# The first load of the second token pass is issued ahead of the last stores of the first pass

## What was changed

`first_again(1, 0, 0)`, the load of unit 32's `ehl` from the kept form, is issued before the last three transfers of the first pass. `keep_second(UNITS - 1, ...)`, the store of unit 31's `fhl`, is issued after the `ehl` load of unit 33 and before the `fhl` load of unit 32. The waits inside each of these functions are as they were.

```diff
+            first_again(1, 0, 0)
             keep_first(UNITS - 1, E - 1, UE - 1)
             second_weights(UNITS - 1, E - 1, UE - 1)
             keep_second(UNITS - 2, E - 1, UE - 2)
-            keep_second(UNITS - 1, E - 1, UE - 1)
             for p in range(1, PASSES):
                 for s in range(UE):
-                    first_again(p, 0, s)
+                    if p > 1 or s:
+                        first_again(p, 0, s)
+                    if p == 1 and s == 1:
+                        keep_second(UNITS - 1, E - 1, UE - 1)
                     if s:
                         second_again(p, 0, s - 1)
```

## The program it belongs to

```python
def _moe2_ref(x, w_gate, w1, w2):
    logits = x @ w_gate
    logits = logits - logits.max()
    P = np.exp(logits)
    for _ in range(8):
        P /= P.sum(1, keepdims=True) + 1e-09
        P /= P.sum(0, keepdims=True) + 1e-09
        P *= N / E
    out = np.zeros((N, D), dtype=np.float32)
    for e in range(E):
        h = np.maximum(x @ w1[e], 0.0)
        out += P[:, e:e + 1] * (h @ w2[e])
    return out.astype(np.float32)
```

## Where the time went without the edit

| what | value |
|---|---|
| median of 3 runs | 2045.03 us (2042.49 to 2045.41) |
| the profiled execution: its own time, its span | 2042.6 us, 2040.9 us |
| TensorE busy | 2019.8 us, 99% of the span |
| VectorE, ScalarE, GpSimd busy | 63%, 31%, 31% |
| TensorE in the chain that ended last | 96% |
| `ehl` loads from the kept form, 1792 KB each, median to landing | 7.3 us |
| `ehl` stores to the kept form, 1792 KB each, median to landing | 6.7 us |
| `fw` loads, 512 KB each, median to landing | 4.3 us |
| issue of unit 31's `ehl` store, of its `fw` load | 1001.09 us, 1008.40 us |
| ScalarE's split for unit 31's `fhl` begins | 1019.59 us |
| VectorE's last split of the second pass's token operands ends | 1025.90 us |

### Profiler output for the unedited kernel

How to read it: one execution, slowest core, us unless ns; L and a number is a source line. 1 busy time by engine, 2 the same in 40 slices (tenths; PEclk the granted TensorE clock), 3 DMA queues, 4 the chain that set the end, 5 groups by cost and what they waited for, 6 DMA issues and landing times.

```text
span 2040.9 us, 34208 instructions
## 1 busy us (share of the span) xinstructions
PE 2019.8 (99%) x11800; PEld 1857.6 (91%) x11800; DVE 1290.1 (63%) x2700; ACT 629.9 (31%) x1443; POOL 626.8 (31%) x923
## 2 busy tenths in 40 slices
PE   8999999999999999999979999999999999999999
PEld 6999999999988999899879999999989998998998
DVE  8877768756586556555645655655666565565565
ACT  7665656545333233233311111111121111111111
POOL 5545545565576666768520000000000000000000
PEclk9999999999999999999989999999999999999999
DMA  5544534223566676766664555555456555545452
GB/s 152 134 108 123 129 101 123 78 74 88 185 249 248 261 251 246 270 239 257 222 250 178 196 181 189 179 196 186 173 202 209 187 184 191 190 174 200 176 186 109
DMA packets 119709, 371.13 MB, mean 182 GB/s; under 512 B 27968, under 2 KB 61248, under 8 KB 95040
## 3 DMA queue, kind: packets, MB, share of 16 engines
q1 hardware_dynamic: 119328, 369.64, 52.6%
q10 hardware_dynamic: 288, 0.30, 0.0%
HBM read 272.91 MB, written 96.99 MB: 181 GB/s over the span
## 4 chain that ended last, share of the span: by engine, by line
PE 96%; DVE 2%; ACT 1%; DMA 0%; issue 0%; POOL 0%; SPq 0%; ACTq 0%; DVEq 0%; POOLq 0%
PE bank L1015 38%; PE bank L955 34%; PE bank L888 10%; PE bank L895 10%; PE bank L879 1%; PE bank L841 1%; PE bank L853 1%; DMA ehl<-kept 0%; DVE prob L1359 0%; PE bank L861 0%; PE bank L811 0%; PE bank L837 0%; ACT prob L1097 0%; POOL fhl L773 0%; PE bank L1035 0%
## 5 line engine op out<-in xcount | busy, mean ns | idle before, releaser
L955 PE MATMUL bank<-xh,ehl 128*128 128x384 f32 x2688 | 702.2, 336 | 10.8 <-DMA ehl<-kept 10.8
L1015 PE MATMUL bank<-fhl,gh 128*128 128x512 f32 x2304 | 712.1, 390 | 0.4 <-DVE z_sb L1523 0.4
L1532 DVE SCALAR_TENSOR_TENSOR z_sb<-bank,gate,z_sb 128x512 f32<-128x512 f32 x540 | 404.5, 749 | 254.2 <-PE bank L1015 254.2
L1015 PEld LDWEIGHTS bank<-fhl,gh 128*128 128x128 f32 x2304 | 430.5, 188 | 86.3 <-DVE z_sb L1523 0.6
L955 PEld LDWEIGHTS bank<-xh,ehl 128*128 128x128 f32 x2688 | 488.7, 188 | 15.3 <-issue 11.7
L955 PE MATMUL bank<-xl,ehl 128*128 128x384 f32 x1344 | 450.6, 335 | 0.0
L1015 PE MATMUL bank<-fhl,gl 128*128 128x512 f32 x1152 | 450.1, 391 | 0.0
L1081 ACT ACTIVATE p<-bank 128x384 f32<-128x384 f32 x96 | 47.2, 492 | 743.8 <-PE bank L955 743.8
L1015 PEld LDWEIGHTS bank<-fhl,gl 128*128 128x128 f32 x1152 | 216.2, 188 | 45.3
L955 PEld LDWEIGHTS bank<-xl,ehl 128*128 128x128 f32 x1344 | 253.1, 188 | 3.6
L1484 DVE SCALAR_TENSOR_TENSOR gl<-bank,gh 128x384 fp32r<-128x384 f32 x384 | 204.2, 553 | 62.3 <-ACT gh L1215 51.3
(11 more groups left out here) (122 smaller groups left out, 2195.7 us busy)
## 6 DMA issues: line engine op xcount, KB each, us to landing
ehl<-kept SPq DMA_DIRECT2D x64, 1792.0 KB, 7.3
fhl<-kept SPq DMA_DIRECT2D x64, 1024.0 KB, 4.8
kept<-ehl SPq DMA_DIRECT2D x32, 1792.0 KB, 6.7
kept<-fhl SPq DMA_DIRECT2D x32, 1024.0 KB, 6.1
stage<-in_moe_w_in_dram SPq DMA_DIRECT2D x64, 256.0 KB, 2.9
stage<-in_moe_w_out_dram SPq DMA_DIRECT2D x64, 256.0 KB, 2.7
fw<-in_moe_w_dram SPq DMA_DIRECT2D x32, 512.0 KB, 4.3
ew<-in_moe_w_dram SPq DMA_DIRECT2D x32, 256.0 KB, 2.8
```

Source lines behind the costliest of these rows:

```text
L955: done = pe.matmul(ps, w[r][:, a, kc, :], x[:, b, kc, :], start=(first and kc == 0 and w is eh and x is xh), stop=(kc == 1 and w is el), s ...
L1015: done = pe.matmul(z_ps[t % 3][:, :], x[:, c, at], w[r][:, c, :], start=(c == 0 and x is ghf and w is fh), stop=(c == 1 and x is glf))
L1532: dve.scalar_tensor_tensor(out=z, in0=ps, scalar=weight, in1=z, op0=ALU.mult, op1=ALU.add).then_inc(z_free, 1)
```

## On the chip

Faster: a run takes 0.68% less time than it did.

The changed kernel takes 2029.59 us (median of 4 runs, 2029.13 to 2031.19); the kernel before took 2043.76 us in the runs beside it (median of 4, 2042.07 to 2045.41). The ratio is 0.9932, 95% interval 0.9915 to 0.9949: faster by some 14 us. The profiled execution took 2029.71 us, its span is 2028.0 us (2040.9 before).

What follows compares the result with a forecast made beforehand. TensorE was taken to set the time nearly everywhere, waiting for a weight load from DRAM only once. Idle 10.8 us plus slow restart 2.5 us gave 13.3 us; 2045.0 - 13.3 = 2031.7 us, range 2029 to 2035.

Steps and rivals of the forecast that it cites:

- What held the load: SyncE's queue stands at unit 31's `fhl` store until GpSimd's split ends at 1024.97; unit 32's `ehl` load issues at 1025.49.
- When the load lands: Unit 32's `ehl` load, issued at about 1000, is over by about 1017 even beside the `ehl` store, ahead of 1023.73.
- The loads behind it, and the token operands: Unit 33's `ehl` and unit 32's `fhl` loads, issued near 1016 and 1026, are wanted at about 1039 and 1046.
- The idle time: TensorE's one wait for a weight load, between first and second pass: 10.8 us saved.
- The slow restart: After the idle time, at granted clock 0.54, 42 matmuls took 9.86 us against 7.32: 2.5 us saved.
- The way to a slower kernel: Early load delays unit 31's `fw` load over 25 us, its `tokens` ending after 1044: some 2050 us; slower 0.02.
- The prices that the prediction put on a late split: GpSimd's split a few us late would leave some 2036 us; one ending after 1044, some 2050 us.
- The two terms of the sum: TensorE's idle 10.8 us and the slow restart's 2.5 us, together 13.3 us saved.

## Afterwards

### Why the prediction was right

The main cause, outright: the kernel before had one wait of TensorE for a weight load, 10.8 us long, because the load of the second pass's first weights (unit 32's `ehl`) stood in SyncE's queue behind a store (unit 31's `fhl`) that waits for GpSimd's split; after the wait TensorE ran for some 5 us at the lower clock, which cost 2.6 us more. The change takes both away. Forecast 2031.7 us (range 2029 to 2035), measured 2029.59 us; forecast gain 13.3 us, measured 14.2 us by the medians and 13.4 us by the two traces, from the start of unit 31's `hidden` to the start of unit 33's.

- **What held the load.** Said: the queue stands at the store of unit 31's `fhl` until the split ends at 1024.97 us, and the load behind it is issued at 1025.49. Shown: with the load alone moved ahead of the store the kernel took 2030.05 us, with the store alone moved behind the next load 2029.88 us. Each half brings all of the gain, and the two have only one thing in common: unit 32's load no longer stands behind that store. The lines of the kernel before are SyncE's wait (us in total, times, longest) and its queue (start us, us, what; two `fhl` stores and two `ehl` loads are merged):

```profile
SPq L291 <- POOL fhl L773: 15.7, 1, 15.7
1008.91 16.47 SPq L569 DMA_DIRECT2D kept<-fhl  x2
1025.49 1.32 SPq L578 DMA_DIRECT2D ehl<-kept  x2
```

  In the Trainium skill, "DMA: Bandwidth & Descriptors", section "Anatomy of one DMA — SWDGE (gpsimd) path", it is said of transfers issued by GpSimd that DMA engines do not wait on semaphores and that a wait takes place on the issuing sequencer before dispatch. For SyncE this trace agrees: SyncE waited 15.7 us for the split, the DMA engines moved nearly nothing in the last 9 us of it, and the load went out 0.5 us after it.
- **When the load lands.** Said: issued at about 1000, over by about 1017 at the latest. Measured: issued at 1000.59, landed after 9.5 us, at 1010.1, while TensorE came to it at 1024.20. The load and the `ehl` store beside it each took longer than the 7 to 9 us that the prediction gave them (the store 12.8 us where it had been 5.9), but both were over by 1014.4, within the bound, and nobody waited for them.
- **The loads behind it, and the token operands.** Said: unit 33's `ehl` is issued near 1016, unit 32's `fhl` near 1026, and they are wanted near 1039 and 1046. Measured: issued at 1016.10 and 1026.00; TensorE's list of waits has no weight load at all, and unit 33's `hidden` starts at 1039.71. The prediction named no wait for the second pass's token operands, though `hidden` now starts earlier: VectorE's last split of them ends at 1025.44 + 0.94 = 1026.38, and only the last of the seven products needs it, which begins near 1030.4. That left some 4 us.
- **The idle time.** Said: 10.8 us. The changed kernel has none at this place. With the load held back until it landed 3.8 us late the kernel took 2035.42 us, 5.8 us more than with the change: 3.8 us idle and 1.8 us of slower matmuls. Holding the load by a chosen amount brings back its share of the time, so it is the landing that sets it.
- **The slow restart.** Said: 2.5 us, read from 9.86 us for 42 matmuls against 7.32. Measured 2.56 us between the chains. The stretch that the prediction took its clock of 0.54 from, 1025 to 1037 us, is mostly idle time; the level during the slow matmuls is in the second of these rows of the kernel before (the idle time, then 5 us of matmuls; each row has the window, its length, the busy time of TensorE, its weight loads, VectorE, ScalarE and GpSimd; the last three numbers are granted clock, DMA share, GB/s):

```profile
1023.70:1034.50 10.80, 0.03 (x1) 0.00 (x0) 2.87 (x4) 0.00 (x0) 9.62 (x17) 0.60 0.82 316
1034.50:1039.50 5.00, 4.97 (x16) 5.00 (x17) 0.56 (x1) 0.49 (x1) 0.52 (x1) 0.50 0.97 415
```

  With 56 matmuls in the idle time of the kernel before, the load came as late but the 42 matmuls took 7.52 us at a granted clock of 1.00. In the Trainium skill, "TensorE: Matmul & The Clock Gate", section "Part 1: The HAM clock gate", the lower clock (1.2 GHz) is described as the default state, which activity releases. The traces agree: the granted clock was 0.50 in the 5.0 us from 1034.50, back at 1.00 from 1040 on while TensorE worked, and 1.00 in the idle time and behind it where the 56 matmuls filled it.
- **The way to a slower kernel.** Said: the early load might delay unit 31's `fw` load by over 25 us, given little chance. Its landing was delayed by 2.1 us (6.7 against 4.6), and ScalarE took it up only 4.4 us after it had landed. The prices that the prediction put on a late split were too high. GpSimd's split ended at 1025.45, 6.1 us before TensorE came to unit 31's `tokens` at 1031.51, so a split a few us late would have cost nothing, not the 4 us said; and an estimate from the same rows puts a split that ends at 1044 at 1044 - 1031.5 = 12.5 us of idle time, about the time of the kernel before and not 2050 us.

The forecast was 2.1 us above the measured median. The median of the kernel before that it started from, 2045.03 us, came down to 2043.76 us with one more run; that is not an error of any term. The two terms of the sum together measured 13.37 us against 13.3. The 0.8 us left between the medians' difference and the traces' lie within the interval of the ratio (0.9915 to 0.9949, some 10 to 17 us).

### What to carry to other kernels

Where one queue issues loads and stores in program order, look at each boundary between phases for a load that is ready to go and stands behind a store that isn't: the chain shows it as a load issued right after a store whose wait just ended. In these runs each order that let the load land before its reader came was worth the same: either half of the change was enough, and the two together only widened the margins. Unit 32's load had 14.1 us to spare and unit 33's 14.6; with the store's move alone the first had 4.0, with the load's move alone the second had 3.5. When a wait of TensorE is removed, count the slower matmuls after it as well, and read them from the same group of matmuls elsewhere in the trace.

### What the runs showed of the hardware

- The clock's price was not in proportion to the idle time: 10.8 us of idle time were followed by 2.56 us of loss, 3.8 us by 1.8 us. It went with the time that TensorE worked at the lower level of 1.2 GHz: from 1034.5 to 1039.6 us after the longer idle time, from 1028.5 to 1031.9 us after the shorter one. Matmuls of this shape followed each other every 0.32 us there and every 0.17 us at the upper level, so about half of these times, 2.6 and 1.7 us, is an estimate of the loss, and it comes near both.
- After the shorter idle time the granted clock fell only once TensorE was at work again: 1.00 in the 3.8 us of idle time, 0.50 from 1028.5 us, 0.4 us after the first matmul. In the longer one it fell at 1025.9 us, 2.2 us after the last matmul, sooner than in the shorter one, where 4.2 us passed. Why it came at another distance is not shown.
- A load and a store of 1792 KB each, issued 1 us apart, took 9.5 and 12.8 us; the same store without the load took 5.9 us.
